# Two PSUM places for the turned blocks of an attention, in the stretch before the mixed pieces

### Which function is being tuned?

```python
def _attn_ref(q, k, v, tau):
    scale = 1.0 / np.sqrt(q.shape[-1])
    scores = scale * np.matmul(q, k.transpose(0, 1, 3, 2))
    thresh = np.max(scores, axis=-1, keepdims=True) - tau
    scores = np.where(scores >= thresh, scores, -1000000000.0)
    scores = scores - np.max(scores, axis=-1, keepdims=True)
    attn = np.exp(scores)
    attn = attn / (np.sum(attn, axis=-1, keepdims=True) + 1e-09)
    return np.matmul(attn, v).astype(np.float32)

def _moe_ref(x, w_in, w_out):                 # 2304 tokens, 512 -> 2048 -> 512
    h = x @ w_in
    return ((h * np.clip(h + 3.0, 0.0, 6.0) / 6.0) @ w_out).astype(np.float32)

def _moe2_ref(x, w_in, w_out):                # same sizes
    h = x @ w_in
    return ((h * (1.0 / (1.0 + np.exp(-1.702 * h)))) @ w_out).astype(np.float32)

# attention, then x = heads side by side [2304, 512], then _moe_ref, then _moe2_ref
```

### What does the change do?

With nine blocks for a pair of heads `BATCH_SLOTS` is 36 and `LAG` is 8, so `SINGLE` is 40. `tr` and `mm` become one PSUM tensor of four banks of 512 columns. The bank of the mixed pieces (`mix_out`) and that of the products with v (`pv_out`) change places, so that `mix_out` is the bank behind those of the turned blocks. Blocks below 40 with an odd number are turned into columns 896 to 1535, all others into columns 0 to 639 as before. The turn of a block below 40 waits at its start for the low part of the block before the one ahead; only its fifth piece waits for the low part of the block ahead. Odd blocks take their pieces in the order 1, 2, 3, 4, 0, since piece 0 lies in the bank that the other place also reaches into. From block 40 on the place and the waits of the start are the old ones. The first part of each mixed tile waits for the low part of block 39.

```diff
+    SINGLE = BATCH_SLOTS + LAG - 4
...
-        tr = ctx.enter_context(nc.psum_tensor("tr", [P, 2, 512], F32))
-        mm = ctx.enter_context(nc.psum_tensor("mm", [P, 2, 512], F32))
-        pv_out, mix_out = mm[:, 0, :], mm[:, 1, :]
-        turned_p = tr[:, :, :].rearrange("p a n -> p (a n)")[:, 0:WIDE]
+        tr_mm = ctx.enter_context(nc.psum_tensor("tr_mm", [P, 4, 512], F32))
+        tr, mm = tr_mm[:, 0:2, :], tr_mm[:, 2:4, :]
+        mix_out, pv_out = mm[:, 0, :], mm[:, 1, :]
+
+
+        turned_p = tr_mm[:, :, :].rearrange("p a n -> p (a n)")[:, 0:WIDE]
+        turned_q = tr_mm[:, :, :].rearrange("p a n -> p (a n)")[:, 1536 - WIDE:1536]
...
+        def turned_columns(x):
+            return turned_q if x < SINGLE and x % 2 else turned_p
+
         def turned_place(x):
             if kind(x) != MID:
-                return turned_p.rearrange("p (c n) -> p c n", c=CHUNKS)
-            return turned_p.rearrange("p (c h n) -> p c h n", c=CHUNKS, h=2)
+                return turned_columns(x).rearrange("p (c n) -> p c n", c=CHUNKS)
+            return turned_columns(x).rearrange("p (c h n) -> p c h n", c=CHUNKS, h=2)
...
             def turn(x):
                 pe.wait_ge(mask_done, x + 1)
-                wait(pe, pt_lo_done, x)
-                wait(pe, inv_copied, x // SLOTS)
-                for c in range(CHUNKS):
-                    m = pe.transpose(turned_p[:, c * P:c * P + P], prob[:, x % PROBS, c * P:c * P + P], ident[:, :])
+                place = turned_columns(x)
+
+                wait(pe, pt_lo_done, x - 1 if x < SINGLE else x)
+                order = (1, 2, 3, 4, 0) if place is turned_q else range(CHUNKS)
+                for c in order:
+                    if c == order[-1]:
+                        wait(pe, pt_lo_done, x)
+                        wait(pe, inv_copied, x // SLOTS)
+                    m = pe.transpose(place[:, c * P:c * P + P], prob[:, x % PROBS, c * P:c * P + P], ident[:, :])
                 m.then_inc(turned, 1)
...
                 if p < FC:
+                    if p == 0 and begin == 0:
+                        pe.wait_ge(pt_lo_done, SINGLE)
                     if p == 0:
```

### What does the profiler show before the change?

The page is one execution under the profiler, slowest core; times in us unless marked ns, Lnnn a source line. Parts: engine busy times, 40 slices in busy tenths (PEclk is TensorE's granted clock), DMA queues, the critical chain, the costliest instruction groups (busy, mean ns, idle before and its releaser), DMA issues.

```text
span 1088.9 us, 18054 instructions
## 1 busy us (share of the span) xinstructions
PE 1051.0 (97%) x6504; PEld 987.8 (91%) x6504; DVE 803.8 (74%) x1436; ACT 601.4 (55%) x1073; POOL 473.8 (44%) x558
## 2 busy tenths in 40 slices
PE   4888899999999999999999999999999999999998
PEld 3767699999999999999999999998998989898897
DVE  4889978788888878676785747897574798666561
ACT  4888876767777777644452515544351636334240
POOL 3566756455645565435360504145140506324050
PEclk9999999999999999999999999999999999999999
DMA  4446553435334452563215032432203043331302
GB/s 118 126 120 179 147 137 93 120 106 151 93 119 126 132 137 76 135 161 104 82 62 171 4 116 78 121 119 68 97 1 125 13 126 116 97 117 39 107 1 87
DMA packets 102824, 112.41 MB, mean 103 GB/s; under 512 B 28096, under 2 KB 81488, under 8 KB 102736
## 3 DMA queue, kind: packets, MB, share of 16 engines
q1 hardware_dynamic: 102432, 110.97, 35.5%
q10 hardware_dynamic: 304, 0.30, 0.1%
HBM read 78.12 MB, written 33.10 MB: 102 GB/s over the span
## 4 chain that ended last, share of the span: by engine, by line
PE 88%; DVE 5%; issue 3%; ACT 2%; DMA 1%; POOL 1%; SPq 0%; DVEq 0%; POOLq 0%; ACTq 0%
PE score L866 12%; PE score L826 11%; PE mm L826 9%; PE score L742 8%; PE mm L780 7%; PE mm L771 7%; PE tr L757 7%; PE tr L866 6%; PE mm L787 6%; PE score L864 5%; PE tr L826 4%; PE tr L864 2%; PE mm L864 2%; PE score L787 2%; DVE prob L969 2%
## 5 line engine op out<-in xcount | busy, mean ns | idle before, releaser
L1605 POOL TENSOR_TENSOR gd_lo<-act_ring,gd_hi 128x384 fp32r<-128x384 f32 x144 | 157.5, 1114 | 350.2 <-ACT gd_hi L1390 348.4
L1280 ACT ACTIVATE pt_hi<-tr 128x640 fp32r<-128x640 f32 x144 | 101.5, 705 | 97.2 <-PE tr L757 96.6
L987 DVE TENSOR_TENSOR pt_lo<-tr,pt_hi 128x640 fp32r<-128x640 f32 x144 | 118.3, 821 | 13.6 <-ACT pt_hi L1280 12.7
L961 DVE TENSOR_REDUCE neg_max<-score 128x1 f32<-128x576 f32 x144 | 108.0, 750 | 23.7 <-PE score L742 21.2
L742 PE MATMUL score<-k_hi,q_sp 128*128 128x288 f32 x320 | 98.1, 322 | 23.1 <-DVE prob L969 14.2
L1569 POOL TENSOR_SCALAR thresh<-neg_max,tau_abs 128x1 f32<-128x1 f32 x144 | 41.6, 289 | 174.2 <-DVE neg_max L961 173.8
L969 DVE SCALAR_TENSOR_TENSOR prob<-score,thresh,prob 128x576 f32<-128x576 f32 x144 | 116.3, 808 | 0.0
L757 PE MATMUL tr<-ident,prob 128*128 128x128 f32 x720 | 106.4, 280 | 8.9 <-issue 6.4
L1275 ACT ACTIVATE prob<-score,neg_max 128x576 f32<-128x576 f32 x144 | 106.3, 738 | 9.1 <-DVE neg_max L961 8.7
L757 PEld LDWEIGHTS tr<-ident,prob 128*128 128x128 f32 x720 | 84.0, 143 | 20.1 <-issue 19.2
L742 PEld LDWEIGHTS score<-k_hi,q_sp 128*128 128x128 f32 x320 | 62.6, 196 | 33.2 <-DVE prob L969 23.3
(11 more groups left out here) (193 smaller groups left out, 3136.5 us busy)
## 6 DMA issues: line engine op xcount, KB each, us to landing
pair_raw<-x_t_scratch SPq DMA_DIRECT2D x36, 384.0 KB, 3.8
q_raw<-in_qT SPq DMA_DIRECT2D x64, 144.0 KB, 2.8
k_raw<-in_kT SPq DMA_DIRECT2D x62, 144.0 KB, 2.9
raw_a<-in_w_out SPq DMA_DIRECT2D x48, 128.0 KB, 2.2
o_parts_scratch<-o_t SPq DMA_DIRECT2D x32, 160.0 KB, 1.8
x_t_scratch<-x_raw SPq DMA_DIRECT2D x8, 576.0 KB, 3.2
part_t_scratch<-y_out SPq DMA_DIRECT2D x8, 576.0 KB, 3.8
y_ring<-part_t_scratch SPq DMA_DIRECT2D x24, 192.0 KB, 2.8
```

Of the source, the lines that this page charges most:

```text
L961: dve.tensor_reduce(neg_max[:, r:r + 1], score[:, g % 2, :, 0:HALF], AX.XY, ALU.max, negate=True).then_inc(max_done, 1)
L987: dve.tensor_tensor(pt_place(pt_lo, x), turned_place(x), pt_place(pt_hi, x), ALU.subtract).then_inc(pt_lo_done, 1)
L1280: act.activation(pt_place(pt_hi, x), turned_place(x), ACT.Copy).then_inc(pt_hi_done, 1)
L1605: pool.tensor_tensor(gd_lo[:, u, c, :], act_ring[:, g % 3, :], gd_hi[:, u, c, :], ALU.subtract).then_inc(g_lo_done, 1)
```

### What were the times without the change?

| | |
|---|---|
| median of 3 runs | 1088.36 us (1088.03 to 1089.76) |
| the profiled execution | 1090.75 us, span 1088.9 us |
| TensorE (PE) busy | 1051.0 us, 97% of the span |
| VectorE (DVE) busy | 803.8 us, 74% |
| ScalarE (ACT) busy | 601.4 us, 55% |
| GpSimd (POOL) busy | 473.8 us, 44% |
| chain that ended last | PE 88%, DVE 5%, issue 3%, ACT 2% |

### Faster or slower?

The edit hardly moved the run time (-0.25%).

The changed kernel takes 1087.39 us (median of 12 executions, 1086.2 to 1088.57). The kernel before took 1090.05 us beside it (median of 12, of which one took 1712.4 us; without that one 1089.8 us), and the ratio is 0.9975 with a 95% interval from 0.9967 to 0.9983: faster by about 2.7 us. Measured once more against the kernel before, the same code gave 0.9982 (0.9972 to 0.9991).

A forecast was written before the change was run, and what follows sets the result against it. Before the mixed pieces, low part, turn and high part (about 2.44 us) were to bound the blocks; 24 waits at up to 0.25 us, two thirds counted, give 4 us, hence 1084.6 us, between 1082.0 and 1087.4 us.

The forecast's parts named there:

- A ring of low part, turn and high part: Blocks before the mixed pieces: low part, turn, high part follow each other in about 2.44 us; the change cuts this.
- VectorE's own round: Blocks before the mixed pieces: VectorE's row maximum, mask and low part take 2.44 us a block (93.34 to 95.78).
- Each turn 0.2 to 0.3 us earlier: Blocks before the mixed pieces: first four turns start when the scores end, bringing each turn about 0.2 to 0.3 us forward.
- 24 waits at up to 0.25 us: VectorE's idle time before low parts, 20 to 110 us: 6 us at most, two thirds counted, 4 us.
- blocks with such copies: Blocks before the mixed pieces where ScalarE's own copies make the high part late; part of the third not counted as won.
- What is won ahead stays won: Behind 128 us TensorE is full (120.00 of 122 us), so the gain made earlier is kept.
- the change adds no work: In the turns: five transposes stay five and the instruction order is kept.
- nothing would be won from 110 to 128 us: Stretch from 110 to 128 us: VectorE is busy 17.30 of 18 us, so no gain there.
- The strongest way to the other side: Wait only moves to ScalarE's queue and TensorE's scores; order costs a few tenths, 1088.7 us; chance of within 0.2%: 0.17.

### Why the prediction had the mechanism right, the size too large and the end wrong

**The main cause.** The kernel got faster by 2.7 us (ratio 0.9975, 0.9967 to 0.9983) because the turn of a block below 40 no longer waits at its start for the low part ahead. With the second PSUM place and the exchanged banks kept, but the waits back in front of the first piece, the ratio was 0.9999 (0.9989 to 1.0009), and blocks 6 to 40 took 87.19 us, as in a second traced execution of the kernel before (87.14 us) and not as in the changed kernel (84.26 us).

**The time of 1084.6 us, from 1082.0 to 1087.4 us.** It stands for 3.8 us less than the 1088.36 us that three executions of the kernel before had given; the median of twelve was 1090.05 us, and the gain 2.7 us. Both errors push the time up, and 1087.39 us lies inside the range by 0.01 us, which is luck. So is the side of 0.2% on which the gain falls: the two measurements gave 0.25% and 0.18%.

**A ring of low part, turn and high part bounds these blocks: right.** The prediction added it up to about 2.44 us. When the row maximum was halved in the kernel before, the low parts stayed 2.44 us apart and VectorE stood idle for 0.52 us ahead of each; only 0.36 us of 5.4 was won over 18 blocks. The same edit in the changed kernel won 3.30 us. So the ring was there and the change did cut it.

**VectorE's own round is 2.44 us, as long as the ring: too long.** This is the period of the blocks and not VectorE's work. Where VectorE waits for nothing, its row maximum, mask and low part take 2.14 us from one low part to the next (99.74 to 101.88 us in the changed kernel). What holds a quiet block, one without extra work, after the change is a second ring: the mask frees the place of the scores, TensorE computes the next scores, VectorE takes their row maximum and the next mask follows, 2.38 us in all (masks at 89.17 and 91.55 us, scores from 90.04 to 90.84 us, row maximum at 90.88 us). VectorE is idle for 0.15 us in each such block. This is read from the trace; no run shortened the scores.

**Each turn 0.2 to 0.3 us earlier: somewhat too much.** In a quiet block the turn starts 0.78 us after the low part ahead instead of 0.93, thus 0.15 us earlier. What a quiet block gains is only 0.06 us, from 2.44 to 2.38 us, since the second ring is already the next bound.

**The sum, 24 waits at up to 0.25 us and two thirds of that, 4 us: the size too large.** Between two traces without a stretch at half clock it is 2.9 us from block 6 to block 40. Most of it falls in seven blocks, taken from mask to mask: 10, 17, 19, 26, 28, 35 and 37 give 0.31, 0.36, 0.19, 0.36, 0.19, 0.35 and 0.76 us. In blocks 17, 26 and 35 ScalarE has its longest extra copies (0.47 and 1.05 us) between two high parts. The earlier high parts ahead let it enter them earlier, and the block falls from 2.80 to 2.44 us. The prediction had counted blocks with such copies as places where little could be won; they were where most was won. What the gains of blocks 10, 19 and 28 consist of was not taken apart; VectorE copies an inverse there, and with the wait for the inverse moved back in front of the turn they stayed whole.

Block 37 is partly luck. There a VectorE operation on nine columns met GpSimd's additions. In the kernel before:

```profile
108.98 0.80 POOL L1578 TENSOR_TENSOR x_raw<-x_raw,x_low 128x288 f32<-128x288 f32 x1
109.07 0.74 DVE L976 TENSOR_SCALAR total_e<-total 128x9 f32<-128x9 f32 x1
```

and in the changed kernel, where it began late in an earlier operation of GpSimd:

```profile
103.96 1.29 POOL L1602 TENSOR_TENSOR w_out_lo<-stage,w_out_hi 128x512 fp32r<-128x512 f32 x1
...
105.00 0.29 DVE L991 TENSOR_SCALAR total_e<-total 128x9 f32<-128x9 f32 x1
105.20 0.81 POOL L1593 TENSOR_TENSOR x_raw<-x_raw,x_low 128x288 f32<-128x288 f32 x1
```

It took 0.74 us before and 0.29 us after the change, which is 0.45 us of the 0.76, and both times it ended 0.03 to 0.04 us behind the operation of GpSimd that was running when it began. That holds for all 16 such operations in each of the six traces with the whole row maximum: 0.16 to 0.17 us where GpSimd ran nothing, and otherwise an end 0.02 to 0.05 us behind GpSimd's. The Trainium skill, SBUF — State Buffer, section "Who interferes with whom", says that VectorE and GpSimd share one port pair as an exclusive lock: a VectorE instruction in a mode that uses both of its port pairs, which a tensor_scalar can enter, is blocked until a GpSimd instruction that was first is done, and the other way round. The rows agree with it in time, but no run took GpSimd's operations away.

**What is won ahead stays won, and the change adds no work: wrong.** This is the step whose mechanism failed. The lead was about 0.4 us smaller after the mixed pieces, and at the end of the attention another 1.1 us went: the load of x waits for the last stores of the attention and left 3.32 us after the first of them, that of the inverses, instead of 2.24 us, and TensorE, which had not waited there, stood idle for 0.7 us. A second traced execution of the changed kernel shows the same (3.11 us). The transposes stayed five, but the program had 18193 instructions instead of 18054. That nothing would be won from 110 to 128 us holds: from block 37 to block 40 both kernels take 8.15 us. With only the wait for the inverse moved back in front of the turn, it had 18058, blocks 6 to 40 were as fast (84.19 us), neither loss was there, and the ratio was 0.996 (0.9945 to 0.9975). So the placing of that one wait on the fifth piece costs about 0.4 us in the mixed pieces and 1.1 us behind them, and gives nothing. The intervals of this ratio and of the changed kernel's overlap; it is the traces that show the two losses gone.

How the longer program delays the store is seen but not settled. In all three traces with 18193 instructions a packet of the code-load queue falls into the first 1.0 us behind the issue of the store of the inverses, and the store of the heads' parts beside it lands after 2.5 to 2.8 us. In the five with 18054 to 18059 instructions none falls there (it starts 0.8 to 1.4 us ahead of the issue), and the store lands after 1.8 us. No run moved the code loads alone.

**The strongest way to the other side, that nothing would be won: it did not come.** Its first half is in the trace: the wait did move, to TensorE's scores waiting for the mask (3.9 to 11.7 us from 20 to 110 us) and the row maximum waiting for the scores (4.2 to 6.1 us). It took back only part.

**A stretch at half clock was not in the forecast.** The first trace of the kernel before lost 1.1 us there:

```profile
56.00:58.00 2.00, 1.01 (x6) 0.81 (x7) 1.42 (x4) 2.00 (x4) 2.00 (x2) 1.00 0.23 71
58.00:60.00 2.00, 2.00 (x11) 2.00 (x10) 1.50 (x4) 1.18 (x3) 1.55 (x3) 0.52 0.76 211
```

These are busy times in stretches of 2 us; the number after the five engines is the granted clock. TensorE was busy for 1.01 of 2 us at full clock, 2.4 GHz, and then had 0.52 of it, close to 1.2 GHz. Three of the four traces whose turns wait at their start have such a stretch between 56 and 130 us, and none of the four whose turns start early.

The mean granted clock on record for each execution says how often this comes. In the trace with this one stretch it is 0.998, in the one without 1.000. It is 0.998 or less in 22 of 27 executions of the kernel before and in 9 of 10 with the waits put back, but in 8 of 22 of the changed kernel and in 1 of 4 with only the inverse's wait back in front. So the earlier turns go with fewer such stretches. The executions above 0.998 have a median of 1089.43 us in the kernel before (5) and 1087.57 us in the changed one (14), 1.9 us apart; the remaining part of the 2.7 us may come from the stretches. That is a difference between groups of executions and not an experiment on the clock.

### What carries over to other kernels?

When two engines hand one buffer back and forth, add up the ring: here 0.82 + 0.74 + 0.70 us and the steps between, 2.44 us. A second place pays only as far as the next bound, here a second ring of mask, scores and row maximum with 2.38 us, and more in the blocks where another engine has extra work; the quick proof of a ring is to shorten an operation outside it and see whether the period moves. A period is not an engine's own work: look for the idle time inside it before it is called that engine's bound. A wait moved to a later instruction that already waits for something may add instructions all through the program, here 135; compare the instruction counts, and follow the lead over the old kernel to the end, since it can be lost at a store that a later stage waits for.

### What did the runs show of the hardware?

- Why the fifth piece still has to wait: the two places share one bank of PSUM. The Trainium skill, PSUM — Partial Sum Buffer, section "PSUM bank collisions raise a hardware error", says that engines must be kept apart by bank, even at different columns. All kernels here obey it, so no run shows a collision; in the changed kernel the rows show that obeying it costs nothing, since the low part ahead ends before the fifth piece is due (at 90.72 us, the turn being from 90.68 to 91.39 us).
- TensorE's start is not the same in each execution. In the first trace of the changed kernel the scores' products take 0.44 us each and start 0.24 us apart until 28.8 us; in its second trace they take 0.29 us and start 0.13 us apart from 22.1 us on, and block 6 comes at 28.28 instead of 29.95 us. The profile prints a granted clock of 1.00 for these first microseconds of both. The Trainium skill, TensorE: Matmul & The Clock Gate, section "What's actually happening", says that the length of the slow start differs between runs of the same kernel; the two traces agree, with 1.7 us between them, more than half of what the whole change gains.
- With the wait for the inverse beside another one in front of the fifth piece the program has 135 instructions more than with it in front of the first piece (18193 and 18058), and loses 0.05 us about once in nine blocks.
- A store of 160 KB landed 2.5 to 2.8 us after its issue in the three traces with a code-load packet of 0.02 MB starting 0.5 to 0.6 us behind the issue of the small store ahead of it, and after 1.8 us in the five without. It is an observation; the code loads alone were not moved.
